# Remainders of eight weight pieces by an adding transfer instead of a GpSimd subtraction

## The edit

For pieces 8 to 15 ScalarE writes, after hi, also minus hi into lo, over raw. GpSimd then issues a transfer that reads the piece again from HBM and adds it onto lo. Each of these eight pieces has a semaphore of its own, on which PE waits before it first reads the piece; pieces 0 to 7 stay as they are.

```diff
+        w_neg, w_sum = sem("w_neg"), [sem(f"w_sum{i}") for i in range(8)]
...
         def split_wait(eng, c):
-            if c in EARLY:
+            if c >= STEPS:
+                eng.wait_ge(w_sum[c - STEPS], 16)
+            elif c in EARLY:
                 eng.wait_ge(w_lo_early, c)
             else:
                 eng.wait_ge(w_lo, c + 1 if c < 1 else c + 1 - len(EARLY))
...
             def round_piece(c):
-                hi, _, raw = piece_of(c)[1]
+                hi, lo, raw = piece_of(c)[1]
                 act.wait_ge(w_loaded[c], 16)
                 act.activation(hi, raw, ACT.Copy).then_inc(w_hi, 1)
+                if c >= STEPS:
+                    act.wait_ge(w_hi, c + 1)
+                    act.activation(lo, hi.bitcast(F32), ACT.Copy, scale=-1.0).then_inc(w_neg, 1)
...
                 if n < 2:
                     lo_piece(EARLY.stop + n)
                 elif STEPS <= n < len(pieces):
-                    lo_piece(n)
+                    src, (_, lo, _) = piece_of(n)
+                    pool.wait_ge(w_neg, n + 1 - STEPS)
+                    nc.gpsimd.dma_start(lo, src, accum_op=ALU.add).then_inc(w_sum[n - STEPS], 16)
```

## The program it belongs to

```python
sig = 1.0 / (1.0 + np.exp(-f_logit))
f = lower_bound + (1.0 - lower_bound) * sig
for t in range(S):                       # S = 6080
    h = f[:, t] * h + (1.0 - f[:, t]) * x[:, t]
    y[:, t] = h
# layer 1: 256 -> 2048 -> 256
h = y @ moe_w_in
P = a[0] + a[1]*h + a[2]*h*h + a[3]*h*h*h
Q = 1.0 + np.abs(b[0])*np.abs(h) + np.abs(b[1])*h*h
x = (P / (Q + 1e-06)) @ moe_w_out
# layer 2: 256 -> 2048 -> 256
h = x @ moe2_w_in
r = np.maximum(h, 0.0)
out = (r * r) @ moe2_w_out
```

## Baseline

| | |
|---|---|
| median of 3 runs | 1124.93 us (1122.35 to 1128.16) |
| the profiled execution, its own time | 1124.51 us |
| its span | 1122.7 us |
| PE busy | 1060.4 us, 94% |
| DVE busy | 977.5 us, 87% |
| ScalarE (ACT) busy | 886.5 us, 79% |
| GpSimd (POOL) busy | 246.4 us, 22% |
| g_hi on DVE (L458), mean of 96 | 1302 ns |
| chain that ended last | PE 70%, DVE 19%, issue 5%, ACT 5% |

### Profiler output for the unedited kernel

How to read it: one execution, slowest core, us unless ns; L and a number is a source line. 1 busy time by engine, 2 the same in 40 slices (tenths; PEclk the granted TensorE clock), 3 DMA queues, 4 the chain that set the end, 5 groups by cost and what they waited for, 6 DMA issues and landing times.

```text
span 1122.7 us, 12086 instructions
## 1 busy us (share of the span) xinstructions
PE 1060.4 (94%) x4608; PEld 876.0 (78%) x4608; DVE 977.5 (87%) x818; ACT 886.5 (79%) x894; POOL 246.4 (22%) x108
## 2 busy tenths in 40 slices
PE   3756999999999999999999999999999999999998
PEld 2545787888888888888888888888888888888876
DVE  7998899899899999899899989989989989878622
ACT  6766888878878888888888788888878887787654
POOL 1323332212122121212122121212122121212000
PEclk9888999999999999999999999999999999999999
DMA  9100000001000001001001000000000000000000
GB/s 319 51 19 19 1 17 22 17 10 29 20 9 29 20 10 29 1 20 38 1 20 35 4 19 20 19 19 19 20 20 19 19 20 1 1 19 1 1 19 19
DMA packets 16600, 27.83 MB, mean 25 GB/s; under 512 B 1184, under 2 KB 6048, under 8 KB 16544
## 3 DMA queue, kind: packets, MB, share of 16 engines
q1 hardware_dynamic: 15856, 25.80, 7.3%
q10 hardware_dynamic: 688, 1.28, 0.3%
HBM read 20.84 MB, written 6.23 MB: 24 GB/s over the span
## 4 chain that ended last, share of the span: by engine, by line
PE 70%; DVE 19%; issue 5%; ACT 5%; DMA 0%; DVEq 0%; ACTq 0%
PE h L216 36%; PE y L216 35%; DVE p_sb L451 3%; DVE lin_sb L448 3%; DVE g_hi L458 3%; DVE gate_sb L417 2%; DVE q_sb L460 2%; DVE p_sb L467 2%; DVE g_lo L469 2%; ACT q_sb L353 1%; ACT lin_sb L351 1%; ACT relu_sb L341 1%; DVE x_lo L441 1%; ACT relu_sb L345 1%; DVE relu_sb L464 0%
## 5 line engine op out<-in xcount | busy, mean ns | idle before, releaser
L550 POOL TENSOR_TENSOR g_lo<-relu_sb,g_hi 128x1024 fp32r<-128x1024 f32 (+1 forms) x85 | 203.4, 2393 | 717.1 <-ACT q_sb L353 697.7
L216 PE MATMUL h<-x_hi,win_hi 128*128 128x512 f32 (+1 forms) x768 | 302.5, 394 | 35.6 <-DVE x_lo L491 16.5
L216 PE MATMUL y<-g_hi,wout_hi 128*128 128x512 f32 (+1 forms) x768 | 302.6, 394 | 23.6 <-POOL g_lo L543 14.3
L216 PE MATMUL h<-x_lo,win_hi 128*128 128x512 f32 (+1 forms) x768 | 300.7, 392 | 0.0
L216 PE MATMUL y<-g_hi,wout_lo 128*128 128x512 f32 (+1 forms) x768 | 300.7, 391 | 0.0
L216 PE MATMUL y<-g_lo,wout_hi 128*128 128x512 f32 (+1 forms) x768 | 300.6, 391 | 0.0
L216 PE MATMUL h<-x_hi,win_lo 128*128 128x512 f32 (+1 forms) x768 | 300.2, 391 | 0.0
L341 ACT ACTIVATE relu_sb<-h 128x1024 f32<-128x1024 f32 (+1 forms) x96 | 97.8, 1019 | 166.2 <-PE h L216 151.9
L216 PEld LDWEIGHTS h<-x_hi,win_hi 128*128 128x128 f32 x768 | 146.7, 191 | 67.4 <-issue 21.7
L216 PEld LDWEIGHTS y<-g_hi,wout_hi 128*128 128x128 f32 x768 | 146.0, 190 | 60.5 <-issue 16.4
L448 DVE TENSOR_TENSOR lin_sb<-lin_sb,h 128x1024 f32<-128x1024 f32 (+1 forms) x96 | 115.8, 1206 | 77.0 <-ACT q_sb L353 76.9
(11 more groups left out here) (40 smaller groups left out, 957.0 us busy)
## 6 DMA issues: line engine op xcount, KB each, us to landing
gate_sb<-f_logit_dram SPq DMA_DIRECT2D x22, 256.0 KB, 2.6
hid_sb<-x_dram SPq DMA_DIRECT2D x11, 512.0 KB, 3.7
out_dram<-y_sb SPq DMA_DIRECT2D x10, 512.0 KB, 2.8
wout_raw<-moe_w_out_dram SPq DMA_DIRECT2D x8, 512.0 KB, 10.3
win_raw<-moe_w_in_dram SPq DMA_DIRECT2D x6, 512.0 KB, 9.3
win_raw<-moe_w_in_dram ACTq DMA_DIRECT2D x2, 512.0 KB, 6.9
out_dram<-y_sb SPq DMA_DIRECT2D x2, 256.0 KB, 2.0
hid_sb<-x_dram SPq DMA_DIRECT2D x1, 448.0 KB, 7.1
```

The lines of the kernel that those rows point to most:

```text
L216: last = nc.tensor.matmul(dst, w[wi], m[mi], start=start and i == 0, stop=stop and i == 2)
L550: nc.gpsimd.tensor_tensor(lo, act2, hi.bitcast(F32), ALU.subtract).then_inc(g2lo_done, 1)
```

## Forecast, written ahead of the run

PE was taken to bound the steady state at 94% busy, waits mostly through DVE the ramp. About 2.7 us of holds saved, less 0.5 to 1 us for ScalarE, netted 2 us: 1124.93 to about 1123 us, range 1118 to 1133.

## Timing with the edit

The edit hardly moved the run time (-0.44%).

| | before | after |
|---|---|---|
| median, us | 1124.82 (8 runs, 1122.35 to 1128.33) | 1120.23 (8 runs, 1119.04 to 1122.23) |
| ratio | | 0.9956, 95% interval 0.994 to 0.9972 |
| the profiled execution, its own time, us | 1124.51 | 1119.62 |
| its span, us | 1122.7 | 1117.8 |

The kernel became 4.6 us faster, where 2 us were predicted. It is a small gain, 0.44%, but clear of the noise: the fastest of the 8 runs before, 1122.35 us, is slower than the slowest of the 8 after.

A forecast was written before the change was run, and what follows sets the result against it.

The forecast's parts named there:

- the half per cent to which the prediction gave its largest chance: For the whole kernel's time: a change of within 0.5%, chance 0.67; faster by over 0.5% had 0.10.
- DVE seems to be held until GpSimd lets go: In the ramp, GpSimd's subtractions lengthen DVE instructions at 102.63, 126.78, 158.29 and 169.85 us: 3.6 us in all.
- PE's backlog hides part of the early holds: PE's backlog, solid from 138 to 162 us, hides part of the holds at 102.63 and 126.78; 0.3 to 0.8 us counted.
- The last pair: The holds of g_hi at 158.29 and x_lo at 169.85 us, about 1.1 us each, counted as 2.2 us saved.
- ScalarE's eight passes cost 0.5 to 1 us: Eight added passes of about 1.05 us; the last three or four meet a busy ScalarE, delaying relu: 0.5 to 1 us charged.
- The transfers have time: The added transfers have over 16 us from issue to the first product reading them, against 10.3 us for a crowded first load.
- The strongest way to slower: Making descriptors occupies GpSimd or its DVE port 1.5 us longer for each of eight: about 1133 us; slower by over 0.5%: 0.23.

## Review

### Why the prediction was right in direction and too small

The predicted time was 1123 us, 2 us below the kernel before; the measured time is 1120.2, 4.6 us below. It lies in the range of 1118 to 1133 us, but the gain is over twice the one that was summed up. The 0.44% is also just within the half per cent to which the prediction gave its largest chance, and the interval (0.28 to 0.6%) reaches past it, so there is some luck in that. **The main cause of the gain is that GpSimd's subtractions no longer hold DVE.** With the subtractions left out and nothing in their place the kernel took 1118.6 us; with an instruction of the same length (2.4 us) put back on GpSimd, and all else of the change kept, it took 1125.8 us. GpSimd's own time was no limit: in the kernel before it idled 5 us or more ahead of each g_lo from 99 to 167 us.

The plain length of an instruction is what it takes when nothing holds it (g_hi 1.28 us, x_lo 1.22 us). What DVE was held, summed over its instructions on the chain, and what came of it:

| kernel | GpSimd's instruction, us | DVE over plain length, us | median, us | above the changed kernel |
|---|---|---|---|---|
| changed | none | 0 | 1120.2 | |
| put back for piece 9, one tile read | 1.89 | 0.21 | 1120.5 | 0.3 |
| put back for piece 9, two tiles read | 2.40 | 0.72 | 1121.6 | 1.4 |
| put back for pieces 14 and 15, one tile read | 1.89 | 1.05 | 1121.6 | 1.4 |
| put back for all eight, one tile read | 1.89 | 1.98 | 1122.2 | 2.0 |
| put back for all eight, two tiles read | 2.40 | 4.19 | 1125.8 | 5.6 |
| before (without ScalarE's pass and transfers) | 2.4 | 3.70 | 1124.8 | 4.6 |

The last column compares medians of different groups of runs; between two groups the median of one and the same kernel, the one before, moved by 0.6 us.

- *DVE seems to be held until GpSimd lets go, 3.6 us in four instructions.* Right. The four were 0.71, 0.74, 1.10 and 1.15 us too long, 3.70 together, and all are at their plain length after. In every kernel these held instructions end 1.1 us after GpSimd's. By the Trainium skill, page "SBUF — State Buffer", section "Who interferes with whom", a DVE instruction with two SBUF inputs contends with a GpSimd instruction that reads SBUF. The trace agrees: g_hi and the x_lo made from hid_sb have two inputs in SBUF and are held, while p_sb, which reads h from PSUM, kept 1.28 us at 101.44 us beside a subtraction, and the x_lo made from y in PSUM kept 1.03 us at 110.04 us. A fifth hold was in neither the prediction's count nor this one: the g_hi at 92.17 us lasted 1.82 us instead of 1.15, and it cost nothing, since DVE then waited 1.14 us for ScalarE where in the changed kernel it waited 1.82.
- *PE's backlog hides part of the early holds, so 0.3 to 0.8 us of 1.45 count.* This step failed. From 123 to 172 us the chain of the kernel before runs on DVE without a break. PE was full from 138 to 162 us, but no step of PE is on the chain from 118 to 172 us, so a full PE hid nothing. The two early holds that were counted came out whole: the x_lo that ends PE's wait at 111 us came 1.15 us earlier, 0.43 of it already there in group 9 (a group is one step of 256 of the hidden width for one tile), so 0.72 for the hold at 102 us, and DVE's lead grew by 0.74 us from group 11 to 12, for the hold at 126 us. The last pair, put at 2.2 us, brought 1.08 and 1.16.
- *Nothing was said of PE's clock.* This was the missing term. The hold at 102 us made PE wait 2.83 us instead of 2.11, and in the profile of the kernel before the granted clock then fell from 2.4 to 1.2 GHz (0.62 and 0.53 of the full clock in the two stretches from 112 to 116 us, 1.00 in the changed kernel), which cost 1.59 us on the chain. It doesn't follow each time. With an instruction of the old length put back for all pieces, the same wait was followed by no dip in the one execution that was profiled, the fastest of 12. From group 8 to the third tile that execution took 3.73 us more than the changed kernel, for 4.19 us of holds. From group 12 to 14, where the added work costs the changed kernel 0.62 us, it took 0.22 us less than that kernel, a hold of 0.40 us included, so hold and added work are not both paid there. With the instruction put back for piece 9 alone there was a dip, and its 12 runs spread from 1119.8 to 1123.0 us. The Trainium skill, page "TensorE: Matmul & The Clock Gate", section "What's actually happening", says that the window in which PE's activity is watched is free-running and isn't reset when a kernel starts. Waits of one length with a dip behind them in 2 of 3 profiles would fit that; no run shows that this is the cause.

  The kernel before has a gap in its times as well: of its first 23 runs beside the experiments 11 lie from 1122.2 to 1123.6 us and 12 from 1124.7 to 1125.6. A dip in some runs and not in others would do that. The mean granted clock of the single runs speaks for it in these 23: it is 0.985 in 10 of the lower 11 and 0.982 or 0.983 in 11 of the upper 12. In the 23 runs of the second group all 9 lower runs have 0.985, but so have 6 of the 14 upper ones. Which dip it would be is not shown, as there is another at the last tile in some profiles. The mean of the first 23 runs is 1124.0 us, 0.7 below their median, so the size of the gain is not known closer than that.
- *ScalarE's eight passes cost 0.5 to 1 us.* The size is right for passes and transfers together: 0.8 us on the ramp against the kernel with neither. That it is ScalarE's is read from the rows and not shown by a run. ScalarE is busy 9.87 us of 10 from 120 to 160 us, and in group 13 DVE now waits 0.24 us for it where it didn't before; from group 12 to 14 DVE's lead shrank by 0.62 us. This is the row on DVE's timeline of the changed kernel:

```profile
141.21 1.22 DVE L454 TENSOR_TENSOR lin_sb<-lin_sb,h 128x1024 f32<-128x1024 f32 x1 [0.24 <-ACT q_sb L359]
```

  With subtractions, passes and transfers all out, the median was 1.7 us lower than with the change, of which the ramp shows 0.8.
- *The transfers have time.* Right: 6.1 to 6.4 us to landing where 16 were there, and PE waits for none.
- *The strongest way to slower, descriptors holding DVE for longer than the subtraction.* It didn't happen. GpSimd's issue takes 1.2 to 1.3 us. At 165.90 x_lo starts inside an issue, 0.22 us before its end, and keeps 1.22 us. With the instruction of the old length put back for all pieces, the g_hi at 171.44 us ran beside an issue for 0.74 us and kept 1.27. By the same section of "SBUF — State Buffer" in the Trainium skill, a DVE instruction with two SBUF inputs doesn't contend with a GpSimd instruction that only writes SBUF. The lengths would fit that, if an issue only writes; the trace doesn't show what an issue reads.

The sum from rows: 3.70 of holds, less 0.76 for ScalarE, plus 1.59 of clock is 4.53, against a lead of 4.67 us gained between 88 and 172 us in the two profiles; 0.14 has no row. Without the clock it is 2.94, where 2 were predicted: the backlog step makes the difference of about 1 us, and the clock the rest.

### What to carry to other kernels

When DVE sets the pace, look beside its longest instructions for a GpSimd elementwise instruction that overlaps them: the excess over the same instruction's plain length can be time on the chain, even where GpSimd is idle 78% of the span. Price such an excess from the chain, not from how full PE is: 0.7 us at 102 us came out whole, and 0.7 us at 92 us cost nothing, since DVE waited behind it anyway. When runs of one kernel fall into two groups, look at which of them the profile is from. A wait of PE of 2.8 us instead of 2.1 was followed by a dip of the clock in 2 of 3 profiles, and the dip cost 1.6 us more.

### What the runs showed of the hardware that was not expected

- GpSimd's add of a 128x1024 tile to itself takes 1.89 us, of two different tiles 2.40 us; DVE is held accordingly.
- A transfer of 512 KB issued by GpSimd and added onto SBUF lands in 6.1 to 6.4 us and costs GpSimd 1.2 to 1.3 us, also while DVE runs instructions with two SBUF inputs: in the kernel with the two-tile instruction put back, the issue at 104.26 us took 1.21 us beside a g_hi that lasted until 105.03.
- The clock can also fall late. PE waits 2.03 us at the last tile in all eight profiles (at 1073.54 us in the changed kernel). Behind that wait the granted clock falls in six of them (to 0.83 of full in the 10 us around it in the changed kernel, to 0.91 before). It stays at 1.00 in the other two, the one-tile instruction put back for all eight pieces and the two-tile one for piece 9 alone. First the changed kernel (10 us), then these two:

```profile
1070.00:1080.00 10.00, 7.97 (x28) 6.10 (x27) 1.23 (x1) 4.97 (x5) 0.00 (x0) 0.83 0.14 52
1070.00:1080.00 10.00, 7.97 (x35) 6.29 (x34) 2.45 (x2) 5.14 (x6) 0.00 (x0) 1.00 0.14 52
1070.00:1080.00 10.00, 7.97 (x35) 6.29 (x34) 2.36 (x2) 5.33 (x6) 0.00 (x0) 1.00 0.14 52
```

  From PE's wait at 194 to 199 us to the end these two take 921.8 us and the other six 923.3 to 923.6, so this dip too costs about 1.6 us.
